# Attention and two expert layers in one kernel: unit 1's pooled copy, one filler product, the order of splits and the issue of two weight chunks are moved

**Trace summary.** One profiled execution on the slowest core, in us unless ns is written; L12 is line 12 of the kernel. 1 busy time (PEld: TensorE's weight loads), 2 busy tenths in 40 slices (PEclk: granted clock), 3 DMA queues, 4 the chain that ended last, 5 costly groups with the idle time before them and its releaser, 6 DMA issues.

```text
span 630.5 us, 11284 instructions
## 1 busy us (share of the span) xinstructions
PE 617.0 (98%) x4752; PEld 573.6 (91%) x4752; DVE 281.0 (45%) x477; ACT 236.4 (37%) x443; POOL 243.3 (39%) x210
## 2 busy tenths in 40 slices
PE   4999999999999999999999999999999999999997
PEld 3699999999999999999888999888999888999886
DVE  7555663534354233656332356332455332455332
ACT  4855563334334324444320344320344420344220
POOL 5575460010004314785720285620286610384000
PEclk9999999999999999999999999999999999999999
DMA  9592310110000004110000410100420100310111
GB/s 348 233 401 80 109 37 1 52 36 2 1 1 1 1 33 168 34 38 31 33 1 0 167 60 9 35 0 10 159 68 1 34 1 19 149 34 2 51 50 50
DMA packets 9314, 40.02 MB, mean 63 GB/s; under 512 B 1184, under 2 KB 1312, under 8 KB 7712
## 3 DMA queue, kind: packets, MB, share of 16 engines
q1 hardware_dynamic: 9120, 39.19, 17.3%
q10 hardware_dynamic: 144, 0.12, 0.1%
HBM read 36.95 MB, written 2.36 MB: 62 GB/s over the span
## 4 chain that ended last, share of the span: by engine, by line
PE 95%; DVE 2%; ACT 1%; DMA 1%; issue 1%; POOL 0%; SPq 0%; DVEq 0%; ACTq 0%
PE banks L796 31%; PE banks L719 28%; PE banks L686 15%; PE banks L706 15%; PE banks L593 1%; PE banks L606 1%; PE banks L656 1%; PE banks L644 1%; DMA q_in<-q_dram 1%; PE banks L622 1%; PE banks L615 1%; PE banks L678 0%; PE banks L589 0%; POOL w_lo L1454 0%; DVE a_pool L1177 0%
## 5 line engine op out<-in xcount | busy, mean ns | idle before, releaser
L719 PE MATMUL banks<-t_form,a_form 128*128 128x288 f32 x768 | 117.7, 295 | 0.0
L796 PE MATMUL banks<-w_hi,eg_hi 128*128 128x512 f32 x288 | 112.1, 389 | 0.0
L796 PE MATMUL banks<-w_hi,eg_lo 128*128 128x512 f32 x288 | 112.1, 389 | 0.0
L796 PE MATMUL banks<-w_lo,eg_hi 128*128 128x512 f32 x288 | 112.0, 389 | 0.0
L719 PEld LDWEIGHTS banks<-t_form,a_form 128*128 128x128 f32 x768 | 107.3, 188 | 0.0
L686 PE MATMUL banks<-x,w_hi 128*128 128x384 f32 x376 | 98.1, 342 | 0.2 <-DVE g_lo L1305 0.2
L719 PE MATMUL banks<-b_form,a_form 128*128 128x288 f32 x576 | 92.0, 295 | 0.0
L1032 ACT ACTIVATE eg_hi<-h 128x1024 fp32r<-128x1024 f32 x36 | 38.2, 1061 | 118.7 <-PE banks L796 118.7
L719 PEld LDWEIGHTS banks<-b_form,a_form 128*128 128x128 f32 x576 | 81.8, 188 | 0.2
L686 PEld LDWEIGHTS banks<-x,w_hi 128*128 128x128 f32 x376 | 67.3, 188 | 1.6 <-issue 0.7
L1303 DVE SCALAR_TENSOR_TENSOR banks<-g_full,consts,banks 128x384 f32<-128x384 f32 x48 | 29.8, 622 | 80.0 <-ACT g_full L1072 79.8
(11 more groups left out here) (115 smaller groups left out, 838.9 us busy)
## 6 DMA issues: line engine op xcount, KB each, us to landing
a_raw<-w_dram SPq DMA_DIRECT2D x16, 512.0 KB, 3.2
w_lo_full<-w_dram SPq DMA_DIRECT2D x4, 2048.0 KB, 8.3
v_buf<-vwin_dram SPq DMA_DIRECT2D x6, 512.0 KB, 6.9
w_raw<-w_in_dram SPq DMA_DIRECT2D x3, 1024.0 KB
w_raw<-w_out_dram SPq DMA_DIRECT2D x3, 1024.0 KB
q_in<-q_dram SPq DMA_DIRECT2D x6, 384.0 KB, 5.5
out_dram<-acc SPq DMA_DIRECT2D x6, 256.0 KB, 2.0
v_tok<-vtok_dram SPq DMA_DIRECT2D x1, 1280.0 KB, 8.2
```

Source lines behind the costliest of these rows:

```text
L719: mm = e.matmul(bank_of(u, which), w, m, start=start and k == 0 and j == 0, stop=k == KB // 2 - 1 and j == 2, skip_group_check=True)
L796: mm = e.matmul(bank, a[:, f, :], w[:, f, :], start=(f == 0 and j == 0), stop=(f == E_BLOCKS - 1 and j == 2))
```

**Starting point.**

| what | value |
|---|---|
| time, median of 3 runs | 633.21 us (632.39 to 633.27) |
| the profiled execution: its time, its span | 632.62 us, 630.5 us |
| TensorE busy, share of the span | 617.0 us, 98% |
| VectorE, ScalarE, GpSimd busy | 45%, 37%, 39% |
| granted TensorE clock, all 40 slices | 0.9 or more of full speed |
| VectorE, sums of units 0 and 1 (L1204) | start at 22.66 and 24.69 us, 1.15 us each |
| VectorE, low parts of x's four blocks (L1181) | 25.76 to 28.27 us |
| first load behind the wait for unit 2's scores | issued at 30.44 us |
| DMA rate from 34 to 44 us | 422 GB/s |
| up product of step 4 | starts at 43.4 us |

**Reference program.**

```python
def _attn_ref(q, k, v):            # batch 2, heads 8, seq 576, head_dim 64
    # pooled branch: q, k, v averaged over 4 neighbours, softmax attention,
    # result repeated 4 times along the sequence
    out_up = np.repeat(sm_attn(q_d, k_d, v_d), 4, axis=2)
    # local branch: softmax over the band |i - j| < 4
    out_local = softmax(np.where(mask, scores, -1e9)) @ v
    return out_up + out_local

def _moe_ref(x, w_in, w_out, s, b):     # x 1152 x 512, w_in 512 x 2048
    r = np.maximum(x @ w_in, 0.0)
    return (s * (r * r) + b) @ w_out

def _moe2_ref(x, domain_probs, w1, w2):  # 4 experts, 512 x 1024 and 1024 x 512
    p = domain_probs / (domain_probs.sum(-1, keepdims=True) + 1e-09)
    return sum(p[:, e:e + 1] * (np.maximum(x @ w1[e], 0.0) @ w2[e]) for e in range(4))

def reference(**kwargs):
    return _moe2_ref(_moe_ref(_attn_ref(q, k, v) as 1152 x 512, ...), ...)
```

**Modification.** ScalarE copies unit 1's pooled values before the high parts of x, not between the second and the third, and the high part of the weight block (1, 0) is made after x's four high parts, not between them. TensorE makes one filler product, whose result nobody reads, instead of two. GpSimd makes the low parts of the weight blocks (1, 0) and (1, 1) only when x's four low parts are made. The loads of chunks 2 and 3 are issued behind the wait for unit 2's scores, no longer ahead of it.

```diff
@@ sync engine: loads
             load_half(1, 0)
             load_half(0, 1)
             load_half(1, 1)
+
+            e.wait_ge(scored, 3)
             load_chunk(2)
             load_chunk(3)
 
-            e.wait_ge(scored, 3)
             e.wait_ge(pooled_k0, UNITS_PER_BATCH)
             e.dma_start(k_all[1][:, :, :, :], k_d[1].rearrange("u p h s -> p u h s")).then_inc(ld_k1, 16)
@@ tensor engine
             e.wait_ge(atp_copied, 2)
             values(1)
 
-            for i in range(2):
-                e.matmul(banks[:, 4, :], ident, work0["a_loc"][:, 0:512], start=True, stop=True)
+            e.matmul(banks[:, 4, :], ident, work0["a_loc"][:, 0:512], start=True, stop=True)
@@ scalar engine
             split_high((0, 0))
             copy_up(0)
             split_high((0, 1))
-            x_high(0)
-            x_high(1)
             copy_up(1)
+            for b in range(MLP_TILES[0][1]):
+                x_high(b)
             split_high((1, 0))
-            x_high(2)
-            x_high(3)
             spread_queries(2)
             split_high((1, 1))
@@ gpsimd
             pool_queries(1)
             pool_queries(2)
-            for block in PRELUDE_SPLITS:
+            for block in PRELUDE_SPLITS[:2]:
+                split_low(block)
+
+            e.wait_ge(x_lo, MLP_TILES[0][1])
+            for block in PRELUDE_SPLITS[2:]:
                 split_low(block)
```

**Forecast.** The prediction took the first up product's wait for x's high parts as the bound, with a 98% busy tensor engine behind it. High parts ending earlier summed to 0.8 us gained, the filler adding nothing: 632.4 us, range 631.3 to 633.5 us.

**Effect.** New time over old: 0.9973, so close to no change.

| | before | changed |
|---|---|---|
| median | 633.14 us (8 runs, 632.39 to 633.90) | 631.49 us (8 runs, 630.70 to 631.96) |
| ratio to before | | 0.9973, 95% interval 0.9965 to 0.9982 |
| profiled execution: time, span | 632.62 us, 630.5 us | 631.96 us, 629.8 us |

The medians differ by 1.65 us, the profiled executions by only 0.66 us: the one of before was among the quicker runs of its kernel, the one of the changed kernel the slowest of its eight. So the two traces can't be set against each other by absolute times. They can from a common event on: the start of the filler product, which TensorE reaches right behind unit 1's local values.

A forecast was written before the change was run, and what follows sets the result against it.

The forecast's parts named there:

- Where the kernel is bound: First up product, starting at 27.03 us, waits for x's high parts; everything behind is a tensor engine 98% busy.
- Earlier high parts: On ScalarE, x's four high parts run back to back and end near 25.6 instead of 26.40 us.
- The issue time behind them: Between the last high part's end at 26.40 us and the first up product at 27.03 us: the rest is issue.
- The dropped filler: TensorE's filler ends near 25.1 us, gaining nothing itself; without dropping it the gain would be cut to some tenths.
- only has to keep off x's low parts: GpSimd's split order must avoid x's low parts, which end at about 27.4 us, just before they are wanted.
- The loads, forecast harmless: Chunks 2 and 3 leave at about 29.6 us and land near 37 us, before ScalarE splits them: tight, but enough.
- The range and the chances: Whole kernel: 631.3 to 633.5 us; faster by over 0.2% 0.25, within 0.2% 0.68, slower 0.07.
- the sum of 0.8 us: Total gain forecast for the kernel, from x's high parts ending earlier on ScalarE; the dropped filler adds nothing itself.

**Why the prediction was right in its range and short in its size.**

The main cause of the measured 1.65 us (633.14 to 631.49 us, ratio 0.9973) is that two parts of the change work together. Unit 1's pooled copy ahead of the high parts lets the first up product start earlier, and GpSimd's wait keeps its split of block (1, 0) off x's low parts, which this product needs in its second half. With ScalarE's old order put back the changed kernel took 632.52 us; with GpSimd's wait taken out, 632.80 us; the kernel before with only these two parts took 631.63 us. Each against the runs of before beside it (633.07, 633.07 and 632.79 us), the change without the copy's move gains 0.55 us, without the wait 0.27 us, and the two parts by themselves 1.16 us. What the wait does was shown by itself: with the wait out, but ScalarE's split of block (1, 0) made later so that GpSimd had nothing to do beside x's low parts, the kernel took 631.52 us.

- **Where the kernel is bound: right.** The prediction said that the first up product waits for x's high parts, not for the gpsimd split that the row of the profile named, and that everything behind is a busy TensorE. In the changed kernel the row names ScalarE's high parts, and from the start of step 1 to the end all eight traces have 598.3 us.
- **Earlier high parts, forecast 0.8 us: right.** Measured from the filler's start their end moved from 2.28 to 1.39 us, 0.89 us.
- **The issue time behind them, taken as unchanged: short by 0.4 us.** The prediction carried 0.63 us from the last high part (26.40) to the first product (27.03) over to the new kernel. There it is 0.25 us. With it the stretch from the start of the filler to the up product of step 1 shrank by 8.07 - 6.90 = 1.17 us. This is the term of the sum that was mis-sized. The 0.63 us were not one fixed delay: the first weight load came 0.27 us behind the last high part, about as in the changed kernel (0.22), and the first matmul only 0.36 us after that load, in the changed kernel 0.03 us. All five traces with one filler have 0.03 us there; the three with two fillers have 0.36, 0.31 and 1.19 us. In one of these three, the changed kernel with two fillers, TensorE was still at the fillers; in the other two it idled for 0.36 and 0.85 us of that time, and what it waited for is open. Nor did the late matmul always cost its full length: with only the copy's move and the wait it came 1.46 us behind the last high part, and a gap of 0.7 us further on was gone instead.
- **The dropped filler, of which the prediction said that without dropping it the gain would be cut to some tenths: wrong.** With two fillers the changed kernel took 631.37 us, and its first product came 0.28 us later than with one, of a stretch that had shrunk by 1.17 us. The prediction's own numbers left room for two: the old fillers end at 26.1 us and the new start was put at 26.2 us.
- **GpSimd's wait, which in the prediction "only has to keep off x's low parts": named, but not priced.** It is worth 1.31 us by the medians (632.80 against 631.49) and 0.82 us in the traces, from the filler to step 1. The row that told it was in the trace of before: one low part of 1.10 us among three of 0.55. Before the change that delay was hidden: the low parts ended at 28.27 us and the low passes were due at 28.44 us. With the earlier start the slack is gone, and the split, which ScalarE now makes ready behind the last high part, meets the last low part instead of the first and delays it by 1.65 - 0.55 = 1.1 us. The forecast gain of 0.8 us took for granted that the wait works, and didn't say what was lost without it. It put the end of the low parts at about 27.4 us, which fits 28.27 less the 0.8 us, with the delay still in it; in the changed kernel they end 2.70 us behind the filler's start, 26.8 us on the clock of before, because all four now take 0.55 us.
- **The loads, forecast harmless: right.** ScalarE did not idle before the splits of chunks 2 and 3, and with the loads put back early the time was 631.32 us.
- **The range and the chances.** The measured gain is twice the sum of 0.8 us, so it was the width of the range that held, with 0.2 us to its lower end, and not the sum. A change of under 0.2% had the chance of 0.68, from a sum of 0.8 us or 0.13%; what came, 0.27% faster, had 0.25.

What stays open: between the filler and step 1 the two traces, each of one execution, account for 1.17 us of the 1.65 us. The other half microsecond would have to lie ahead of the filler, where the start of the same code varied from 23.43 to 25.25 us between profiled executions of kernels that are equal up to there or nearly so. The interval of the ratio of the changed kernel, 0.9965 to 0.9982, is 1.1 us wide, so a rest of this size can be chance. What the wait is worth has the same rest, 1.31 us by the medians and 0.82 us in the traces. No run settles it.

**What to carry to other kernels.**

When an operation is pulled forward, look at its second input too: here a delay that ended 0.17 us before that input was wanted, and so was invisible in the waits, would have become the new limit. A row whose longest instruction is twice its median can tell of such a delay before any wait does; ask what GpSimd was doing in that moment. Compare traces from a common event, here the filler's start, when executions differ by more ahead of it than the change is worth.

**What the runs showed of the hardware.**

- A VectorE subtraction of two on-chip operands, 128x384, took 0.55 us alone. It took 1.65 us in the kernel without GpSimd's wait, where a GpSimd subtraction of 128x512 had started about 0.15 us before it; it ended 0.41 us behind GpSimd's end (28.62 to 29.03 us). In the trace of before the other meeting was of the same kind: the split ran from 25.18 to 26.45 us, the low part from 25.76 to 26.86 us, again 0.41 us behind. The two had run side by side for about 1.24 us in the first case and 0.69 us in the second, and the rest behind GpSimd's end was the same: so the later one made no headway in proportion to the time beside the other, but stood still. GpSimd's own took 1.39 us in the first case instead of 1.28; it had started while the third low part was still running. The Trainium skill, "SBUF — State Buffer", section "Who interferes with whom", says that a VectorE instruction with two SBUF inputs contends with a GpSimd instruction that reads SBUF, that this is an exclusive lock, and that the order of issue decides which of the two blocks; both traces agree with it, 1.65 and 1.10 us against 0.55. Taking the overlap away without a wait, by a later split, gave the same 1.96 us for four low parts and the same time (631.52 us).
- The sums on VectorE (L1204), one of whose two inputs is the accumulator of TensorE, were not delayed by GpSimd: four of them took 1.15 us beside a split (before, 24.69 to 25.84 us, the split from 25.18 us) and 1.15 us with GpSimd idle (ScalarE's old order, 24.10 to 25.25 us).
- TensorE showed a gap with no releaser ("issue") of 0.39 to 0.85 us between the filler and step 1, but not at one place: in six of eight traces in unit 2's pooled scores (0.47 to 0.81 us, 0.74 in the changed kernel), in the changed kernel with the loads of chunks 2 and 3 issued early 0.39 us within the first up product, and in the kernel before with the copy's move and the wait alone 0.85 us ahead of it. In these last two the gap in the pooled scores was absent. What makes it is not known from these runs.
- One filler or two made no difference to the granted clock: it stood at 1.00, the 2.4 GHz level, behind two fillers, through the wait of 0.51 us behind one filler, and also through the 1.40 us with ScalarE's old order:

```profile
20.00:24.00 4.00, 4.00 (x165) 3.67 (x158) 1.15 (x4) 3.01 (x9) 2.55 (x2) 1.00 0.05 18
24.00:27.00 3.00, 1.60 (x7) 0.97 (x6) 2.90 (x8) 2.73 (x5) 0.00 (x0) 1.00 0.00 0
27.00:30.00 3.00, 3.00 (x127) 2.64 (x125) 0.61 (x2) 2.46 (x5) 2.80 (x3) 1.00 0.04 8
```

These are three stretches of the kernel with ScalarE's old order: start and end, length, busy time and instructions of PE, PEld, VectorE, ScalarE and GpSimd, the granted clock, the DMA share and GB/s. TensorE was busy 1.60 us of the 3.00 between 24 and 27 us, and the clock stayed at 1.00.
